# Attention, gated channel mix and token/channel mixer in one kernel: a new order of loads and of all engines' work up to the third tile, scratch round trips held together, 30 warm-up products

**Profiler page.** The page is one execution under the profiler, slowest core; times in us unless marked ns, Lnnn a source line. Parts: engine busy times, 40 slices in busy tenths (PEclk is TensorE's granted clock), DMA queues, the critical chain, the costliest instruction groups (busy, mean ns, idle before and its releaser), DMA issues.

```text
span 464.3 us, 7593 instructions
## 1 busy us (share of the span) xinstructions
PE 454.2 (98%) x2954; PEld 393.1 (85%) x2954; DVE 221.2 (48%) x355; ACT 142.9 (31%) x346; POOL 145.8 (31%) x160
## 2 busy tenths in 40 slices
PE   8989998999999999999999999999999999999997
PEld 7747886788889888888888888899889898999886
DVE  6855988656575535744479325133222322221113
ACT  3845465443564435432121222010210111110110
POOL 4788897813461214642456303000000000000000
PEclk9999998999999999999999999999999999999999
DMA  8999676335404534213243112021102111020002
GB/s 284 307 308 302 203 221 183 87 105 148 131 13 124 159 101 160 70 45 93 75 109 82 27 26 69 0 76 26 26 11 67 18 25 26 4 69 0 1 0 68
DMA packets 51570, 44.63 MB, mean 96 GB/s; under 512 B 23568, under 2 KB 40144, under 8 KB 51536
## 3 DMA queue, kind: packets, MB, share of 16 engines
q1 hardware_dynamic: 51104, 43.77, 33.1%
q10 hardware_dynamic: 432, 0.40, 0.3%
HBM read 33.43 MB, written 7.47 MB: 88 GB/s over the span
## 4 chain that ended last, share of the span: by engine, by line
PE 94%; POOL 2%; issue 2%; DVE 1%; ACT 0%; DVEq 0%; POOLq 0%; ACTq 0%
PE psum L1436 29%; PE psum L1438 28%; PE psum L1437 28%; PE psum L1531 3%; PE psum L1480 2%; PE psum L1443 1%; POOL Xr L519 1%; POOL Pr L508 1%; PE psum L1557 1%; PE psum L1503 0%; DVE Kmax L1041 0%; PE psum L1545 0%; PE psum L1645 0%; POOL KW L492 0%; POOL xkr L537 0%
## 5 line engine op out<-in xcount | busy, mean ns | idle before, releaser
L1436 PE MATMUL psum<-xkr,Wa 128*128 128x384 f32 x320 | 109.0, 341 | 0.0
L1438 PE MATMUL psum<-xkr,Wa 128*128 128x384 f32 x320 | 107.8, 337 | 0.0
L1437 PE MATMUL psum<-xkr,Wa 128*128 128x384 f32 x320 | 107.4, 336 | 0.0
L1413 DVE SCALAR_TENSOR_TENSOR hid<-psum,hid 128x384 fp32r<-128x384 f32 x48 | 26.7, 557 | 122.0 <-ACT hid L1000 122.0
L1000 ACT ACTIVATE hid<-psum 128x384 fp32r<-128x384 f32 x48 | 23.6, 492 | 179.2 <-PE psum L1438 179.2
L1436 PE MATMUL psum<-Wa,hid 128*128 128x512 f32 x192 | 77.1, 402 | 0.0
L1438 PE MATMUL psum<-Wa,hid 128*128 128x512 f32 x192 | 76.4, 398 | 0.0
L1437 PE MATMUL psum<-Wa,hid 128*128 128x512 f32 x192 | 76.1, 396 | 0.0
L1436 PEld LDWEIGHTS psum<-xkr,Wa 128*128 128x128 f32 x320 | 60.1, 188 | 4.0 <-issue 1.3
L1437 PEld LDWEIGHTS psum<-xkr,Wa 128*128 128x128 f32 x320 | 60.1, 188 | 2.6
L1438 PEld LDWEIGHTS psum<-xkr,Wa 128*128 128x128 f32 x320 | 60.0, 188 | 0.0
(11 more groups left out here) (118 smaller groups left out, 632.4 us busy)
## 6 DMA issues: line engine op xcount, KB each, us to landing
RawA<-in_w SPq DMA_DIRECT2D x5, 1024.0 KB, 9.2
RawA<-in_w SPq DMA_DIRECT2D x20, 256.0 KB, 2.7
VW<-in_vwin SPq DMA_DIRECT2D x16, 288.0 KB, 5.0
turned<-pblk SPq DMA_DIRECT2D x44, 96.0 KB, 1.9
PTs<-turned SPq DMA_DIRECT2D x11, 384.0 KB, 3.5
KT<-in_k SPq DMA_DIRECT2D x8, 400.0 KB, 4.9
Vnat<-in_vnat SPq DMA_DIRECT2D x8, 384.0 KB, 6.6
out_x<-X SPq DMA_DIRECT2D x11, 256.0 KB, 2.9
```

The costliest lines, as they stand in the source:

```text
L1413: dve.scalar_tensor_tensor(hid[:, slot, 1, :], bank[n % 2][:, 0:TT], 0.0, hid[:, slot, 0, :].bitcast(F32), ALU.max, ALU.subtract).then_inc ...
L1436: pe.matmul(dst, left[0], right[0], start=start, stop=False)
L1437: pe.matmul(dst, left[0], right[1], start=False, stop=False)
L1438: return pe.matmul(dst, left[1], right[0], start=False, stop=stop)
```

**Old kernel.**

| what | before |
|---|---|
| time, median of 3 runs | 464.94 us (462.79 to 466.63) |
| profiled execution: time, span | 466.23 us, 464.3 us |
| TensorE matmul busy | 454.2 us (98%) |
| VectorE busy | 221.2 us (48%) |
| ScalarE busy | 142.9 us (31%) |
| GpSimd busy | 145.8 us (31%) |
| mean granted TensorE clock | 0.996 |
| HBM read, written | 33.43 MB, 7.47 MB |

**Task.**

```python
def _attn_ref(q, k, v):                      # q, k, v: 2 x 8 x 768 x 64
    B, H, S, D = q.shape
    block, window = (32, 16)
    scale = 1.0 / np.sqrt(D)
    k_sum = k.reshape(B, H, S // block, block, D).max(axis=3)
    v_sum = v.reshape(B, H, S // block, block, D).mean(axis=3)
    scores_l = scale * np.matmul(q, k.transpose(0, 1, 3, 2))
    mask_l = np.abs(pos[:, None] - pos[None, :]) < window
    scores_s = scale * np.einsum('bhsd,bhnd->bhsn', q, k_sum) + np.log(block)
    scores_all = np.concatenate([np.where(mask_l, scores_l, -1e9), scores_s], axis=-1)
    a = softmax(scores_all)
    return np.matmul(a, np.concatenate([v, v_sum], axis=2))

def _moe_ref(x, mu_k, mu_r, w_k, w_v, w_r):  # x: 2 x 768 x 512, w_k: 512 x 1024
    x_prev = np.concatenate([np.zeros((B, 1, D)), x[:, :-1, :]], axis=1)
    xk = mu_k * x + (1.0 - mu_k) * x_prev
    xr = mu_r * x + (1.0 - mu_r) * x_prev
    k = np.maximum(xk @ w_k, 0.0)
    return 1.0 / (1.0 + np.exp(-(xr @ w_r))) * (k * k @ w_v)

def _moe2_ref(x, w_tok1, w_tok2, w_ch1, w_ch2):  # 768 -> 256 -> 768, 512 -> 1536 -> 512
    h = np.maximum(x.transpose(0, 2, 1) @ w_tok1, 0.0) @ w_tok2
    u = x + h.transpose(0, 2, 1)
    return u + np.maximum(u @ w_ch1, 0.0) @ w_ch2

x = attention output, heads side by side (2 x 768 x 512)
out = _moe2_ref(_moe_ref(x))
```

**Patch.**

`write_blocks` and `read_turned` become one function, `round_trip`, so that SyncE issues a group's four scratch writes and its read with no other load between. `WARM` is 30 in place of 36. The lists of SyncE, GpSimd, ScalarE, VectorE and TensorE get another order up to the third tile; each list holds the same calls. The functions called are the same. The diff, cut to its first parts on each engine and whole on TensorE:

```diff
--- before.py
+++ after.py
@@ -293,15 +293,13 @@
                     sp.wait_ge(vsummed, 2)
                 sp.dma_start(Vnat[:, p, :, :], vnat[b, p]).then_inc(vnat_in[p], 16)
 
-            def write_blocks(n):
+            def round_trip(n):
 
                 sp.wait_ge(p_blocked, n - SPREAD + 1)
                 for i in range(NB):
                     sp.dma_start(turned[n - SPREAD, :, :, i, :].rearrange("j a x -> a j x"),
                                  pblk[QB * i:QB * i + QB, :, :, :].rearrange("p j u b -> p j (u b)")).then_inc(p_written, 16)
 
-            def read_turned(n):
-
                 sp.wait_ge(p_written, 16 * NB * (n - SPREAD + 1))
                 sp.wait_ge(attended, n - 1)
                 sp.dma_start(PTs[n % 2][:, :, :].rearrange("p h q -> p (h q)"),
@@ -312,98 +310,87 @@
                 sp.dma_start(RawA[:, at:at + LG, 1, :], weights[:, at:at + LG, :]).then_inc(group_in[i], 16)
 
             load_k(sp, 0)
+            load_v(0)
             load_k(sp, 1)
+            load_vnat(0, 0)
             load_k(sp, 2)
+            load_vnat(0, 1)
             load_q(sp, 2)
-            load_vnat(0, 0)
-            load_vnat(0, 1)
+            load_vnat(0, 2)
             load_k(sp, 3)
-            load_v(0)
-            load_vnat(0, 2)
+            load_k(sp, 4)
+            load_v(1)
             load_q(sp, 3)
-            load_v(1)
             load_vnat(0, 3)
             load_group(4)
+            load_k(sp, 5)
+            load_v(2)
+            load_v(3)
             load_q(sp, 4)
-            load_k(sp, 4)
-            load_v(2)
-            load_q(sp, 5)
-            load_k(sp, 5)
-            load_v(3)
             load_group(0)
             load_group(1)
+            load_k(sp, 6)
+            load_means(sp, 4)
+            load_q(sp, 5)
             load_v(4)
-            load_means(sp, 4)
+            load_k(sp, 7)
+            load_q(sp, 6)
             load_group(2)
-            load_q(sp, 6)
+            load_vnat(1, 0)
+            load_k(sp, 8)
             load_means(sp, 5)
+            load_v(5)
+            load_group(3)
             load_q(sp, 7)
-            load_v(5)
+            load_k(sp, 9)
+            load_vnat(1, 1)
             load_means(sp, 6)
-            load_k(sp, 6)
-            load_group(3)
             load_q(sp, 8)
+            round_trip(5)
             load_means(sp, 7)
-            load_k(sp, 7)
-            load_k(sp, 8)
-            load_vnat(1, 0)
-            load_k(sp, 9)
+            load_vnat(1, 2)
+            load_q(sp, 9)
+            load_vnat(1, 3)
             load_v(6)
-            load_vnat(1, 1)
-            load_q(sp, 9)
-            write_blocks(5)
+            load_v(7)
+            round_trip(6)
+            load_means(sp, 8)
+            round_trip(7)
             load_k(sp, 10)
-            read_turned(5)
-            load_vnat(1, 2)
-            load_vnat(1, 3)
-            write_blocks(6)
-            read_turned(6)
+            load_q(sp, 10)
+            load_v(8)
             load_k(sp, 11)
-            write_blocks(7)
-            load_q(sp, 10)
-            load_v(7)
-            load_means(sp, 8)
-            read_turned(7)
-            load_v(8)
             load_q(sp, 11)
             load_v(9)
+            load_k(sp, 12)
+            round_trip(8)
+            load_k(sp, 13)
+            load_means(sp, 9)
+            load_q(sp, 12)
+            round_trip(9)
+            load_q(sp, 13)
...
                 for i, (slot, col, free) in enumerate(loads[first:last], first):
@@ -549,20 +536,20 @@
             norm_head(1, 0)
             norm_head(1, 1)
             window_means(3)
+            window_keys(4)
             difference(0)
             norm_head(2, 0)
             norm_head(2, 1)
+            window_means(4)
             difference(1)
             mix_low(0, 1, 0)
-            window_keys(4)
+            window_keys(5)
             norm_head(3, 0)
             norm_head(3, 1)
-            window_means(4)
-            window_keys(5)
+            mix_low(0, 1, 1)
             difference(2)
+            difference(3)
             window_means(5)
-            mix_low(0, 1, 1)
-            difference(3)
             group_low(0, 0)
             group_low(0, 1)
             norm_head(4, 0)
@@ -573,70 +560,70 @@
             mix_low(0, 1, 3)
             window_keys(6)
             window_means(6)
+            window_keys(7)
             group_low(1, 0)
+            window_means(7)
+            norm_head(5, 0)
             group_low(1, 1)
-            norm_head(5, 0)
             norm_head(5, 1)
             group_low(2, 0)
-            window_keys(7)
-            window_means(7)
+            window_keys(8)
             group_low(2, 1)
             group_low(2, 2)
             group_low(2, 3)
+            window_means(8)
             group_low(1, 2)
             norm_head(6, 0)
             norm_head(6, 1)
-            window_keys(8)
-            window_means(8)
+            group_low(1, 3)
+            group_low(3, 0)
+            group_low(3, 1)
             window_keys(9)
-            group_low(1, 3)
+            mix_low(1, 0, 0)
             norm_head(7, 0)
-            group_low(3, 0)
-            mix_low(1, 0, 0)
+            window_means(9)
             norm_head(7, 1)
-            window_means(9)
-            group_low(3, 1)
             group_low(3, 2)
             group_low(3, 3)
+            group_low(4, 0)
+            norm_head(8, 0)
+            mix_low(1, 0, 1)
+            group_low(4, 1)
+            group_low(4, 2)
...
             exps(2, 1)
@@ -796,166 +783,166 @@
             exps(3, 1)
             mix_high(0, 1, 0)
             spread_means(2)
+            mix_high(0, 1, 1)
             turned_out(2)
-            mix_high(0, 1, 1)
             spread_means(3)
             keep(2)
             first_means(0)
             turned_out(3)
-            mix_high(0, 1, 2)
             first_means(1)
             keep(3)
+            mix_high(0, 1, 2)
             negate(4)
             exps(4, 0)
             exps(4, 1)
             gate_r(0, 0)
+            mix_high(0, 1, 3)
             gate_r(0, 1)
             gate_r(0, 2)
             turned_out(4)
-            mix_high(0, 1, 3)
             negate(5)
             exps(5, 0)
-            keep(4)
             k_first(0, 0)
             exps(5, 1)
             k_high(0, 0)
             k_first(0, 1)
+            keep(4)
             k_high(0, 1)
             k_first(0, 2)
             negate(6)
             exps(6, 0)
+            mix_chunk(1, 0, 0)
             exps(6, 1)
+            k_first(0, 3)
             k_high(0, 2)
-            k_first(0, 3)
             k_high(0, 3)
-            mix_chunk(1, 0, 0)
+            k_first(0, 4)
             negate(7)
-            k_first(0, 4)
             exps(7, 0)
+            k_first(0, 5)
             exps(7, 1)
-            k_first(0, 5)
             k_high(0, 4)
+            keep(5)
+            k_high(0, 5)
             mix_high(1, 0, 0)
-            k_high(0, 5)
-            keep(5)
+            mix_chunk(1, 0, 1)
             negate(8)
-            mix_chunk(1, 0, 1)
+            exps(8, 0)
             means()
-            exps(8, 0)
             exps(8, 1)
-            mix_high(1, 0, 1)
             k_first(0, 6)
             k_first(0, 7)
-            k_high(0, 6)
+            mix_high(1, 0, 1)
+            negate(9)
             keep(6)
-            negate(9)
             mix_chunk(1, 0, 2)
             exps(9, 0)
+            k_high(0, 6)
+            exps(9, 1)
             mix_chunk(1, 1, 0)
-            keep(7)
-            mix_chunk(1, 0, 3)
             k_high(0, 7)
             mix_high(1, 0, 2)
+            keep(7)
             mix_high(1, 1, 0)
+            mix_chunk(1, 0, 3)
+            mix_chunk(1, 1, 1)
             mix_high(1, 0, 3)
-            mix_chunk(1, 1, 1)
-            exps(9, 1)
+            mix_chunk(1, 1, 2)
+            mix_chunk(1, 1, 3)
             mix_high(1, 1, 1)
-            mix_chunk(1, 1, 2)
             mix_high(1, 1, 2)
-            mix_chunk(1, 1, 3)
+            gate_r(1, 0)
+            negate(10)
...
             gate_r(LAST, 0)
@@ -1206,20 +1193,20 @@
             turned_out(1)
             maxima(3)
             first_mix(0)
-            turned_out(2)
             first_xr(0)
             first_mix(1)
-            first_xr(1)
             sums(3)
             invert(3)
+            turned_out(2)
             turned_out(3)
+            first_xr(1)
             first_mix(2)
+            first_xr(2)
             maxima(4)
-            first_xr(2)
             group_high(0)
             first_mix(3)
+            first_xr(3)
             sums(4)
-            first_xr(3)
             invert(4)
             turned_out(4)
             add_mask(5)
@@ -1228,138 +1215,138 @@
             k_square(0, 0)
             k_low(0, 0)
             sums(5)
+            invert(5)
             k_square(0, 1)
-            group_high(2)
-            invert(5)
             add_mask(6)
```

(287 more changed lines are left out.)

59 lines of the change are left out of this document (23 added, 36 removed).

**Estimate beforehand.** The prediction took TensorE to bound the kernel, its matmuls covering 454.2 of 464.3 us. Its terms summed as 464.9 - 3.8 - 0.7 + 2.0 = 462.4 us; it predicted 462.5 us, range 459.0 to 467.5 us.

**Effect.** About level: a run takes 0.36% less time than it did.

| what | before | changed |
|---|---|---|
| time, median of 22 runs each, taken side by side | 462.99 us (461.36 to 466.86) | 460.67 us (460.04 to 463.93) |
| profiled execution: time, span | 466.23 us, 464.3 us | 460.43 us, 458.5 us |
| TensorE matmul busy | 454.2 us | 451.7 us |
| granted TensorE clock, mean | 0.996 | 1.0 |

The ratio is 0.9964, 95% interval 0.9947 to 0.998: about 1.7 us, small but real. The two profiled executions lie 5.8 us apart, more than three times that. The one of before was near the slow end of its own kernel (466.23 us against a median of 462.99 us), and this matters for all that follows.

What follows compares the result with a forecast made beforehand.

Steps and rivals of the forecast that it cites:

- The wait at group 7: TensorE's 2.19 us gap before group 7's attention product, with slower products behind it; most of 3.8 us expected back.
- slower matmuls: About seven value products behind group 7's attention product, 0.63 us each, not 0.39 us, at the lower clock: another 1.6 us.
- the loads between the writes and the read: SyncE, group 7: scratch writes issued from 67.07 us, read only at 72.75 us, four loads between; the change removes them.
- one more value product ahead of the attention product: TensorE, group 7: the change puts about 2.1 us more work before the attention product, helping win back the 3.8 us.
- The warm-up: TensorE's start: six of 36 warm-up products go, 0.11 us each, winning 0.67 us if nothing else is late there.
- The charges: Losses set against the gains: 1.5 us before group 9's scores and 0.5 us for the rest, 2.0 us together.
- a wait before the scores of group 9: VectorE's new order delays group 8's mask and maxima while TensorE reaches group 9's scores sooner: about 1.5 us charged.
- keys of group 10: Loaded behind the third round trip, some 20 us later; should still land before their scores; 0.5 us charged for the rest.
- the wait of 1.25 us for the value window of group 2: TensorE at 25.37 us: no gain counted, since the same bytes stand ahead of the value window.
- The feared outcome: Round trips on SyncE delay keys and values; TensorE waits two or three times, 2 to 3 us each; near 470 us.

**Why the prediction was right, and which of its terms were wrong.**

**The main cause.** The time fell by 0.36% (ratio 0.9964, 0.9947 to 0.998) mainly because the transfers for attention group 7, the read of its turned probabilities and its value window, are issued early enough on SyncE that TensorE no longer stands before that attention product. In the profile before TensorE waited 2.19 us there and then ran at the lower of its two clock levels, matmuls of 512 columns taking 0.63 us in place of 0.39 us; in the profile after there is neither. With nothing but two transfers of that group moved on SyncE (value window ahead of the scratch writes, the read right behind them) the kernel before took 461.25 us against 462.85 us, ratio 0.9968 (0.9947 to 0.9988). That is 1.6 us by the medians, of the 2.3 us by which those of the whole change differ. With the new start taken out again and the rest kept the ratio was 0.9971 (0.9955 to 0.9986). With the new start alone it was 0.9986 (0.9965 to 1.0008).

**The wait at group 7: the place was right, the size was read from one slow execution.** The prediction took 2.19 us of wait and 1.6 us of slower matmuls, 3.8 us, as what every run pays. From the first k product to the end the profiled executions show 423.8 us before and 420.5 us after, so 3.3 us went in that pair. But the profiled execution of before took 466.23 us, 3.2 us above the median of its 22 runs. With the new start alone the same wait was 1.34 us in the profile, the clock did not fall, and from the first k product to the end it was 421.4 us, only 0.9 us more than after the change. The loss of clock is not what every run pays. The mean granted clock is on record for 52 other executions of the kernel before: in 41 it was 0.999 or 1.0, with a median of 462.62 us, and in 11 it was 0.995 or 0.996, with a median of 464.62 us. The profiled one, at 0.996, belongs with the 11. With the two transfers moved none of 12 executions was so low, and removing the wait gave 1.6 us by the medians, under half of the 3.8 us. The changed kernel still has 4 of 22 at 0.993 to 0.996, at 461.24 to 462.50 us; none of these was profiled, and where their clock fell stays open.

**The mechanism was half told.** The prediction laid the wait on the loads between the writes and the read (it counted four; there are three: the queries of group 10, the value window of group 7 and the means of group 8), and as to the late read the trace bears it out: the read landed at 77.1 us and the product began at 77.43 us. The longest to issue was the window itself: SyncE spent 2.35 us on it, where 0.43 us is usual. Taking them out from between was not enough: with the round trips joined and nothing else moved the kernel took 462.89 us against 462.69 us, since one of those loads was the value window of the same product. Put behind the read it was issued at 71.39 us, and TensorE waited 2.56 us for it. The change works because it also loads that window at 55.15 us, 14 us before the old place. In the profile before, the window was issued at 69.36 us and landed at 74.3 us, just ahead of the 75.24 us at which TensorE stopped; put behind the read it lost that lead and became the later of the two. It does not have to move by 14 us: issued at 64.01 us, ahead of the writes, it was in time as well. The second thing that the prediction had in the change, one more value product ahead of the attention product, is not needed for the gain: the kernel with the two transfers moved does without it. The page "DMA: Bandwidth & Descriptors" of the Trainium skill, in its section on queues, rings and completion order, says that each DMA engine consumes a queue's descriptors in ring order. No run here shows that the window waited behind the read's bytes: it landed 4.2 us after its issue, and the median of all value windows in that execution is 4.7 us.

**The warm-up: 0.7 us expected, nothing measured.** Six products of 0.11 us went, and the start of the scores came 0.64 us sooner, but the new list loads a value window and values for the block means ahead of keys and queries, so that the keys of group 1 were awaited for 0.69 us and the queries of group 2 for 0.88 us. The first attention product began at 15.40 us, 15.35 us before (and at 14.35 to 15.42 us in four other profiles with the old start). With 36 products in the changed kernel the waits were 0 and 0.17 us and the time was 460.90 us; with 30, in another set of runs, it was 460.67 us. The prediction had looked for late data in the old profile, where the loads stand in another order.

**The charges: 2.0 us expected, none found.** The prediction added 1.5 us for a wait before the scores of group 9 and 0.5 us for keys of group 10 that it had loaded some 20 us later. By the two profiles they are issued 15.6 us later (at 70.75 us, 55.18 us before), and the profile after names no wait of TensorE behind 37 us. VectorE was busy 14.20 of 15 us in the old profile from 60 to 75 us, and the prediction took this as full; in the new order it is busy 11.24 us there. The work itself is the same and has been spread: from 30 to 60 us VectorE is busy 24.71 us in place of 23.04 us, from 75 to 90 us 12.32 us in place of 11.23 us. A busy share of an old order is no bound on a new one.

**The start: nothing expected, 2.5 us found in the profiles, about 1 us or less in the times.** The prediction counted nothing for the wait of 1.25 us for the value window of group 2. Of five profiles with the old start only that of the kernel before shows it. In the profile after it is gone, as is a wait of 0.85 us for the last chunk of `Xr`, and the first k product began at 38.03 us, not 40.53 us. But the old start is not always that slow. Of five profiles with the old start, two begin the first k product at 38.06 and 38.15 us and three at 40.04, 40.23 and 40.53 us; three with the new start lie at 37.91, 38.03 and 38.22 us. What the start is worth in the times is small: put alone into the kernel before it gave 0.5 us by the medians (462.22 against 462.69 us), and the changed kernel with the old start took 461.73 us, 1.1 us above the changed kernel's median in another set of runs, but only 0.3 us by the two ratios (0.9971 and 0.9964). The cleanest comparison lies within one set of runs and has 36 warm-up products on both sides: 460.90 us with the new start and 461.73 us with the old one, and all six times of the former lie below ten of the twelve of the latter. So the new order of the start is worth about 0.8 us there, while by itself, in the kernel before, its 0.5 us is not clear of the spread.

**The sum.** -3.8 - 0.7 + 2.0 gave -2.5 us, and the medians differ by 2.3 us, the ratio by 1.7 us. That the size came out is luck: a gain read too large from one profile (3.8 us, about 1.6 us measured) stood against charges that did not come (2.0 us), beside a start whose small gain it had left out. The 462.4 us were also counted down from 464.94 us, the median of three runs, where that of 22 runs is 462.99 us; the time came out at 460.67 us. Only the direction and the place rest on a right step. The feared outcome, near 470 us with waits from the joined round trips, did not appear: SyncE does wait longer for its writes (19.7 us in total against 7.9 us before), but none of this reaches TensorE.

**What to carry to other kernels.**

When a product waits for several transfers, move all of them: joining a write and its read gained nothing while the value window of the same product was put behind them. A list of another engine that was ordered for the old place of an operation gives the gain back: with the attention product set one value product later the 2.2 us wait was gone, but ScalarE stood 1.87 us before its result and a new wait of 1.04 us came on TensorE. And before a gap from one profiled execution is taken as what every run pays, that execution's time is to be set beside the median; here it was 3.2 us above it.

**What the runs showed of the hardware that was not expected.**

TensorE's clock fell behind short waits. After the waits of 2.19 and 2.56 us in an otherwise full stream the matmuls took 0.63 us in place of 0.39 us, and the mean granted clock was 0.66 over 75 to 80 us in the kernel with joined round trips, a stretch shared between the lower level, 1.2 GHz, and the upper, 2.4 GHz. After waits of 1.34 us and 1.04 us the matmuls kept their 0.39 to 0.40 us. The stretch from the first k product to the end puts a price on each, one profile each: 420.5 us with no wait, 421.2 us with 1.04 us of wait, 421.4 us with 1.34 us, 423.8 us with 2.19 us and 424.2 us with 2.56 us. The two waits behind which the clock fell cost 3.3 and 3.8 us, more than their length; the other two cost less than theirs, 0.7 and 0.9 us. Other work differs a little between these kernels too, so the costs are estimates.

One and the same subtraction on GpSimd took 1.89 us in the profile before, where it began 0.03 us after a cast of VectorE (1.23 us), and 0.83 us in the kernel with joined round trips, where it began ahead of the cast:

```profile
30.10 1.89 POOL L519 TENSOR_TENSOR Xr<-X 128x384 f32<-128x384 f32 x1 [0.59 <-ACT X L698]
```

```profile
28.66 0.83 POOL L519 TENSOR_TENSOR Xr<-X 128x384 f32<-128x384 f32 x1 [0.58 <-ACT X L698]
...
28.73 1.84 DVE L1098 CAST Wa<-RawA 128x2048 fp32r<-128x2048 f32 x1 [0.17 <-DMA RawA<-in_w]
```

So in these two profiles the one that began second was stretched: the cast took 1.84 us in the latter, 1.23 us in the former.

The first k product began at 40.53 us in the former and at 38.15 us in the latter, on the same start of the lists. The page "SBUF — State Buffer" of the Trainium skill, under "SBUF: two separate sides", says that VectorE and GpSimd share a pair of ports that one instruction holds to its end while the other is blocked. The durations agree with it. Over the five profiles with the old start the subtraction took 1.89, 1.91 and 1.72 us in the three whose first k product came late (40.0 to 40.5 us), and 0.83 us in the two where it came at 38.1 us. But in the kernel before it also began 1.44 us later than in the one with joined round trips, so the collision is at most a part of the 2.4 us; what sets the rest was not tried and stays open.
